# A spectral mixer with two token MLPs: the layers' inputs transposed by 32-column block loads and VectorE in place of TensorE

**Trace summary.** One profiled execution on the slowest core, in us unless ns is written; L12 is line 12 of the kernel. 1 busy time (PEld: TensorE's weight loads), 2 busy tenths in 40 slices (PEclk: granted clock), 3 DMA queues, 4 the chain that ended last, 5 costly groups with the idle time before them and its releaser, 6 DMA issues.

```text
span 1462.5 us, 21812 instructions
## 1 busy us (share of the span) xinstructions
PE 1400.5 (96%) x8784; PEld 1231.1 (84%) x8784; DVE 752.5 (51%) x1385; ACT 518.3 (35%) x943; POOL 355.3 (24%) x286
## 2 busy tenths in 40 slices
PE   5677899999999999999999999999999999999998
PEld 1445789998888899998888899998888989898998
DVE  2653567664334458674344467674344444444443
ACT  2135444434434434433434433433432222223122
POOL 2340335551212144541222144541210000000000
PEclk8767989999999999999999999999999999999999
DMA  8956534332233332423232332423220000000000
GB/s 262 242 144 215 168 117 121 101 92 86 87 107 99 113 111 84 121 74 99 82 99 87 116 108 83 132 76 97 82 69 30 1 30 30 29 1 30 23 15 22
DMA packets 85728, 134.76 MB, mean 92 GB/s; under 512 B 10440, under 2 KB 51276, under 8 KB 85484
## 3 DMA queue, kind: packets, MB, share of 16 engines
q1 hardware_dynamic: 80476, 126.94, 29.0%
q10 hardware_dynamic: 5152, 6.42, 1.3%
HBM read 81.95 MB, written 51.38 MB: 91 GB/s over the span
## 4 chain that ended last, share of the span: by engine, by line
PE 93%; DMA 3%; issue 1%; ACT 1%; DVE 1%; POOL 1%; ACTq 0%; SPq 0%; DVEq 0%
PE all_bank L104 16%; PE all_bank L105 16%; PE all_bank L106 15%; PE all_bank L1105 13%; PE all_bank L1106 13%; PE all_bank L1107 13%; PE all_bank L1082 3%; DMA pre_in<-a_scr 2%; DMA a_scr<-pre_out 1%; PE all_bank L1018 1%; PE all_bank L1017 1%; PE all_bank L1001 1%; PE all_bank L1121 1%; PE all_bank L992 1%; PE all_bank L984 1%
## 5 line engine op out<-in xcount | busy, mean ns | idle before, releaser
L1105 PE MATMUL all_bank<-all_w_parts,all_hidden_hi 128*128 128x256 f32 x1568 | 444.6, 284 | 0.0
L1106 PE MATMUL all_bank<-all_w_parts,all_hidden_lo 128*128 128x256 f32 x1568 | 440.5, 281 | 0.0
L1107 PE MATMUL all_bank<-all_w_parts,all_hidden_hi 128*128 128x256 f32 x1568 | 440.1, 281 | 0.0
L669 ACT ACTIVATE all_hidden_hi<-all_bank 128x512 fp32r<-128x512 f32 (+1 forms) x400 | 236.1, 590 | 534.1 <-PE all_bank L106 533.8
L873 DVE SCALAR_TENSOR_TENSOR all_hidden_lo<-all_bank,all_hidden_hi 128x512 fp32r<-128x512 f32 (+1 forms) x400 | 270.4, 680 | 294.6 <-ACT all_hidden_hi L669 293.5
L104 PE MATMUL all_bank<-all_turned_lo,all_w_parts 128*128 128x512 f32 (+1 forms) x800 | 314.3, 393 | 2.6 <-DVE all_turned_lo L867 2.6
L105 PE MATMUL all_bank<-all_turned_hi,all_w_parts 128*128 128x512 f32 (+1 forms) x800 | 313.8, 392 | 0.0
L106 PE MATMUL all_bank<-all_turned_hi,all_w_parts 128*128 128x512 f32 (+1 forms) x800 | 313.3, 392 | 0.0
L1105 PEld LDWEIGHTS all_bank<-all_w_parts,all_hidden_hi 128*128 128x128 f32 x1568 | 295.4, 188 | 1.3 <-issue 0.3
L1106 PEld LDWEIGHTS all_bank<-all_w_parts,all_hidden_lo 128*128 128x128 f32 x1568 | 295.7, 189 | 0.8
L1107 PEld LDWEIGHTS all_bank<-all_w_parts,all_hidden_hi 128*128 128x128 f32 x1568 | 295.6, 189 | 0.0
(11 more groups left out here) (110 smaller groups left out, 1417.0 us busy)
## 6 DMA issues: line engine op xcount, KB each, us to landing
all_chunks<-tokens_scr SPq DMA_DIRECT2D x24, 512.0 KB, 4.5
out_y<-all_chunks SPq DMA_DIRECT2D x24, 512.0 KB, 3.0
all_in<-in_x SPq DMA_DIRECT2D x42, 224.0 KB, 3.0
a_scr<-all_out SPq DMA_DIRECT2D x42, 224.0 KB, 2.2
all_in<-a_scr SPq DMA_DIRECT2D x42, 224.0 KB, 3.4
c_scr<-all_out SPq DMA_DIRECT2D x42, 224.0 KB, 2.6
all_in<-c_scr SPq DMA_DIRECT2D x42, 224.0 KB, 3.2
tokens_scr<-all_out SPq DMA_DIRECT2D x42, 224.0 KB, 2.2
```

The lines of the kernel that those rows point to most:

```text
L669: act.activation(hidden_hi[:, m, 0:w], ring[e % 4][:, 0:w], ACT.Relu).then_inc(hi_done, 1)
L1105: pe.matmul(to, hidden_hi[:, m, token], lo, start=m == 0, stop=False)
L1106: pe.matmul(to, hidden_lo[:, m, token], hi, start=False, stop=False)
L1107: done = pe.matmul(to, hidden_hi[:, m, token], hi, start=False, stop=m == M - 1)
```

**Old kernel.**

| what | value |
|---|---|
| time, median of 3 runs | 1464.7 us (1461.19 to 1465.75) |
| time of the profiled execution | 1464.32 us |
| its span | 1462.5 us |
| TensorE (PE) busy | 1400.5 us, 96% |
| TensorE weight loads (PEld) busy | 1231.1 us, 84% |
| VectorE (DVE) busy | 752.5 us, 51% |
| ScalarE (ACT) busy | 518.3 us, 35% |
| GpSimd (POOL) busy | 355.3 us, 24% |
| PE share of the chain that ended last | 93% |
| DMA packets | 85728 with 134.76 MB; under 512 B 10440 |
| PE busy in 220 to 340, 340 to 1340, 1340 to 1463 us | 120.00, 1000.00 and 117.18 us |

**Reference program.**

```python
def _attn_ref(x, filt_r, filt_i):            # x: 4 x 3136 x 256
    X = np.fft.rfft(x, axis=1)
    Y = X * (filt_r + 1j * filt_i)[None, :, :]
    return np.fft.irfft(Y, n=x.shape[1], axis=1).astype(np.float32)

def _moe_ref(x, U, V, w_ch1, w_ch2):         # U: 3136 x 32, V: 32 x 3136, w: 256 x 1024 and 1024 x 256
    h = x.transpose(0, 2, 1) @ U @ V
    u = x + h.transpose(0, 2, 1)
    ch = np.maximum(u @ w_ch1, 0.0) @ w_ch2
    return (u + ch).astype(np.float32)

def _moe2_ref(x, g_ln, w_ch1, w_ch2):
    mu = np.mean(x, axis=-1, keepdims=True)
    var = np.mean((x - mu) ** 2, axis=-1, keepdims=True)
    xn = (x - mu) / np.sqrt(var + 1e-06) * g_ln
    ch = np.maximum(xn @ w_ch1, 0.0) @ w_ch2
    return (x + ch).astype(np.float32)

def reference(...):
    return _moe2_ref(_moe_ref(_attn_ref(x, filt_r, filt_i), ...), ...)
```

**Patch.** Both transposes leave TensorE. A chunk in row order is stored to a scratch in DRAM (512 KB), loaded again by eight transfers as 32-partition strips of 32-column blocks (runs of 128 bytes, 4,096 of them for a full chunk) into `blocks`, and VectorE transposes the 32 x 32 blocks of it into the bank of PSUM, two instructions a chunk. ScalarE's and VectorE's work on the bank follows as before, two places later for x (place 6) and one place later for u (place 13). The token mixing of most chunks moves from place 9 to place 0 of the same step, and the loads of their tokens to place 8 of the step before. Chunk 2 and the first chunks of batches 1 to 3 are mixed at place 9 as before, stored at place 11 and loaded at place 12. In batch 0, the filters come in three portions instead of two halves, the loads of weights and V stand later, and the preparation of V stands behind the last Fourier stage instead of ahead of it.

```diff
+def mixed_late(c):
+    return c == 2 or (c < CHUNKS - 1 and c % PER_BATCH == 0)
+
+def mixed_early(c):
+    return c < CHUNKS and not mixed_late(c)
...
+TURN = {e[:2]: n for n, e in enumerate(e for e in ENTRY if e[0] in "ux" and e[2] == 0)}
...
-HALVES = ((0, PAIRS // 2), (PAIRS // 2, PAIRS))
+PORTIONS = ((0, 3), (3, 8), (8, PAIRS))
...
+    turn_scr = {x: nc.dram_tensor(f"{x}_scr", [CHUNK, D], F32).ap() for x in "ux"}
...
-        xn = mem.sb("xn", [128, NT, D])
+        xn, blocks = mem.sb("xn", [128, NT, D]), mem.sb("blocks", [128, KB, CHUNK])
...
         @block.sync            # batch 0
                 load_f(0)
                 load_w(1)
                 all_stored(PAIRS)
-                for i in range(4):
-                    load_a(i)
+                for i in range(PAIRS):
                     if i >= 2:
                         load_w(i)
-                load_f(1)
+                    load_a(i)
+                    if i == 2:
+                        load_f(1)
+                    if i == 5:
+                        load_f(2)
+                    if i == 7:
+                        sp.wait_ge(tail_cleared, 2)
+                        load_raw(0)
+                    if i == 9:
+                        load_raw(1)
                 sp.dma_start(v_raw[:], V).then_inc(v_loaded, 16)
                 sp.dma_start(gains[:], gain.rearrange("(k p) -> p k", p=128), allow_slow_non_contiguous=True).then_inc(gains_loaded, 16)
-                for i in range(4, PAIRS):
-                    load_w(i)
-                    load_a(i)
-                    if i == 4:
-                        sp.wait_ge(tail_cleared, 2)
-                        load_raw(0)
-                    if i == 8:
-                        load_raw(1)
...
+            def store_turn(x, c):
+                n = tiles(c)
+                if x == "u":
+                    sp.wait_ge(pair_taken, SUM["mix", c, n // 2 - 1] + 1)
+                else:
+                    sp.wait_ge(xn_ready, NT * c + n)
+                if c:
+                    sp.wait_ge(blocks_taken, KB * (TURN[x, c - 1] + 1))
+                source = tokens[c % 4] if x == "u" else xn
+                sp.dma_start(turn_scr[x][0:n * 128].rearrange("(i p) d -> p i d", p=128), source[:, 0:n, :]).then_inc(turn_stored[x], 16)
+
+            def load_blocks(x, c):
+                n, w = TURN[x, c], tiles(c) * 128
+                sp.wait_ge(turn_stored[x], 16 * (c + 1))
+                wait(sp, blocks_taken, KB * n)
+                for k in range(KB):
+                    for a in range(4):
+                        column = 128 * k + 32 * a
+                        sp.dma_start(blocks[32 * a:32 * a + 32, k, 0:w].rearrange("r (b c) -> r b c", c=32),
+                                     turn_scr[x][0:w, column:column + 32].rearrange("(b r) c -> r b c", r=32)).then_inc(blocks_loaded, 16)
...
             load_tokens(0)
+            load_tokens(1)
+            store_turn("u", 0)
+            load_blocks("u", 0)
...
                     c = t + 1
-                    first_of_batch = c % PER_BATCH == 0 and c < CHUNKS - 1
-                    if c < CHUNKS and p == (7 if first_of_batch else 4 if c == 2 else 1):
-                        if first_of_batch:
-                            all_out_stored(3 * PAIRS * (c // PER_BATCH))
+                    if mixed_early(c + 1) and p == 8:
+                        load_tokens(c + 1)
+                    if mixed_late(c) and p == 7:
                         if c == 2:
                             sp.wait_ge(late_split, 2 * M)
+                        else:
+                            all_out_stored(3 * PAIRS * (c // PER_BATCH))
                         load_tokens(c)
+                    if t and p == 1:
+                        load_blocks("x", t - 1)
+                    if c < CHUNKS and p == (2 if mixed_early(c) else 11):
+                        store_turn("u", c)
+                    if c < CHUNKS and p == (8 if mixed_early(c) else 12):
+                        load_blocks("u", c)
+                    if t < CHUNKS and p == PLACES - 1:
+                        store_turn("x", t)
                     if t and p == PLACES - 1:
                         store_tokens(t - 1)
...
         @block.vector
+            def turn(x, c):
+                w = tiles(c) * 128
+                dve.wait_ge(blocks_loaded, 16 * 4 * KB * (TURN[x, c] + 1))
+                for k in range(KB):
+                    e = ENTRY[x, c, k]
+                    wait(dve, lo_done, e - 3)
+                    dve.transpose(ring[e % 4][:, 0:w], blocks[:, k, 0:w]).then_inc(filled, 1)
+                    dve.wait_ge(filled, e + 1)
+                    dve.sem_inc(blocks_taken, 1)
+
             def rest_of_turned(x, c):
                 w = tiles(c) * 128
+                turn(x, c)
...
                     if t < CHUNKS:
                         rest_of_hidden("a", t, 2 * p)
                         rest_of_hidden("a", t, 2 * p + 1)
+                    if mixed_early(t + 1) and p == 0:
+                        mix(t + 1)
                     transform(g + p)
-                if t:
-                    rest_of_turned("x", t - 1)
                 for i in range(4):
+                    if t and i == 2:
+                        rest_of_turned("x", t - 1)
...
-                    if t + 1 < CHUNKS and p == 2:
+                    if mixed_late(t + 1) and p == 2:
                         mix(t + 1)
                     transform(g + 8 + p)
-                if t + 1 < CHUNKS:
-                    rest_of_turned("u", t + 1)
                 for i in range(4):
+                    if t + 1 < CHUNKS and i == 1:
+                        rest_of_turned("u", t + 1)
...
         @block.tensor          # batch 0
-                pe.wait_ge(const_loaded, 32)
+                pe.wait_ge(w_4_split, 1)
+                for i in range(PAIRS):
+                    pe.wait_ge(c_split, i + 1)
+                    wait(pe, rows_copied, i - 1)
+                    last_stage(0, i, bank[i % 2], a_part_hi[i % A_PARTS], a_part_lo[i % A_PARTS])
+                pe.wait_ge(const_loaded, 16)
                 pe.wait_ge(v_loaded, 16)
                 for k in range(PER_BATCH + 1):
                     if k >= 2:
                         pe.wait_ge(v_split, k - 1)
                     block_of = slice(k * CHUNK, min((k + 1) * CHUNK, N))
-                    pe.matmul(bank[6 + k % 2][:, 0:block_of.stop - block_of.start], copies[0:RANK, :], v_raw[:, block_of],
+                    pe.matmul(bank[2 + k % 2][:, 0:block_of.stop - block_of.start], copies[0:RANK, :], v_raw[:, block_of],
                               start=True, stop=True).then_inc(v_replicated, 1)
-                pe.wait_ge(w_4_split, 1)
-                for i in range(PAIRS):
-                    pe.wait_ge(c_split, i + 1)
-                    wait(pe, rows_copied, i - 1)
-                    last_stage(0, i, bank[i % 2], a_part_hi[i % A_PARTS], a_part_lo[i % A_PARTS])
+                    if k == 1:
+                        replicate_t(0)
                 pe.wait_ge(v_split, PER_BATCH + 2)
-                replicate_t(0)
...
-            def turn(x, c, source):
-                for k in range(KB):
-                    e = ENTRY[x, c, k]
-                    bank_free(e)
-                    for i in range(tiles(c)):
-                        done = pe.transpose(ring[e % 4][:, i * 128:(i + 1) * 128], source[:, i, k * 128:(k + 1) * 128], ident[:])
-                    done.then_inc(filled, 1)
-
...
             mix(0)
-            pe.wait_ge(pair_taken, 2)
-            turn("u", 0, tokens[0])
...
+                    if mixed_early(t + 1) and p == 0:
+                        mix(t + 1)
                     transform(g + p)
-                if t:
-                    pe.wait_ge(xn_ready, NT * (t - 1) + tiles(t - 1))
-                    turn("x", t - 1, xn)
...
-                    if t + 1 < CHUNKS and p == 1:
-                        if (t + 1) % PER_BATCH == 0 and t + 1 < CHUNKS - 1:
+                    if mixed_late(t + 1) and p == 1:
+                        if t + 1 != 2:
                             pe.wait_ge(t_split, 2 * ((t + 1) // PER_BATCH + 1))
                         mix(t + 1)
                     transform(g + 8 + p)
-                if t + 1 < CHUNKS:
-                    pe.wait_ge(pair_taken, SUM["mix", t + 1, tiles(t + 1) // 2 - 1] + 1)
-                    turn("u", t + 1, tokens[(t + 1) % 4])
```

More of the change, by code:

```diff
@@ L160, in count_sums @@
     for t in range(CHUNKS + 1):
+        order += [("mix", t + 1, i) for i in range(2) if mixed_early(t + 1) and 2 * i < tiles(t + 1)]
         order += [("a", t, i) for i in range(2) if t < CHUNKS and 2 * i < tiles(t)]
-        order += [("mix", t + 1, i) for i in range(2) if t + 1 < CHUNKS and 2 * i < tiles(t + 1)]
+        order += [("mix", t + 1, i) for i in range(2) if mixed_late(t + 1) and 2 * i < tiles(t + 1)]
         order += [("b", t - 1, i) for i in range(2) if t and 2 * i < tiles(t - 1)]
```

(40 more changed lines are left out.)

12 lines of the change are left out of this document (5 added, 7 removed).

**Effect.** The kernel needs nearly the same time, 0.32% more.

| kernel | median | lowest to highest | executions |
|---|---|---|---|
| before | 1463.61 us | 1460.59 to 1466.47 | 21 |
| after | 1468.08 us | 1463.82 to 1474.01 | 21 |

The ratio of after to before is 1.0032, with a 95% interval of 1.0021 to 1.0043: slower by 0.3%. The profiled execution of after took 1463.82 us (span 1461.9 us), and it is the fastest of its 21; so the profile shows where 40 us of gain went, but not the last 4 us between the medians.

What follows compares the result with a forecast made beforehand. TensorE was taken to bound the kernel from about 200 us on. 1464.7 - 44 (turns) + 11 (head trip) - 2 (batch 0's order) + 6 (late-mixed chunks) + 5 (end) = 1441 us, 8 times in 10 between 1418 and 1476.

Steps and rivals of the forecast that it cites:

- What TensorE is spared: All turns, 48 full and two halves: about 0.9 us each leaves TensorE, 44 us removed.
- VectorE stays under 60% busy: VectorE over the whole kernel: gains about 70 us of work and remains below 60% busy.
- Short runs: Block loads of each turn: 128-byte runs at 30 to 50 ns, 4,096 over 16 engines taking 8 to 13 us, hidden.
- The way named for a slower kernel: Runs cost 84 ns, loads over 21 us, TensorE held about 2 us a step beyond the gain: 1490 us; slower 0.21.
- The head: Before the first layer: chunk 0's store and block loads +11 us; V's preparation +3 and batch 0's load order -5: -2.
- The late-mixed chunks: Four chunks with one place between store and use: VectorE stalls, TensorE by 1 to 2 us each, +6 us.
- The end: Last half chunk: its round trip delays the last layer, +5 us.
- Given back is what nothing hides: Whole kernel: only unhidden trips cost time, at the head +11 and -2, four late-mixed chunks +6, end +5 us.

**Why the prediction was wrong.**

The forecast was 1441 us, faster, with a range of 1418 to 1476 us; measured were 1468.1 us against 1463.6, slower by 0.3% (0.2 to 0.4). The time lies inside the range, but the direction is wrong.

**The main cause.** The gain on TensorE is real: its busy time fell from 1400.5 to 1359.9 us, and a steady step became 1.76 us shorter. It was given back because eight of the 49 turns have too little work, or none, to hide the trip through DRAM, and because VectorE, ScalarE and SyncE, which work in order, pass such a wait on to whatever stands behind it. With those eight turns (u of chunks 0, 1, 2, 6, 12 and 18, x of the last two chunks) done by TensorE again, and the last two rounded in their old place, the kernel took 1423.5 us, ratio 0.973 to the kernel before. With the stores and block loads left out of all turns it took 1432.7 us, so they cost 35 us in all.

**What TensorE is spared: forecast 44 us, right in kind, too large.** 0.9 us a turn was forecast and 0.88 measured. But with no trip at all steps 1 to 23 became 34.4 us shorter and not 40: TensorE was idle for 3.8 us there, 1.6 of them for VectorE's additions ahead of the mixing's new place and 2.2 for ScalarE's copies and the turned operands, which follow VectorE's transposes (0.74 us each). Another 2 us are not explained. "VectorE stays under 60% busy" was true (56%) and no answer to that.

**Short runs: forecast 30 to 50 ns each and 8 to 13 us for the loads of a turn, or 84 ns as the way to a slower kernel; both too dear.** An added packet took 17 ns on average. With runs of 2 KB in place of 128 bytes, in the same eight transfers, the kernel took 1464.1 us, 4 us less, and 7 ns of one DMA engine's time were spared for each packet that was gone. Chunk 0's trip, with nothing to hide it, is long for another reason: 2.9 us for the store, 3.6 us for eight issues one behind the other on SyncE, 2.2 us for the landing, 3.2 us for VectorE's and ScalarE's part. The way named for a slower kernel didn't happen: in four steady steps near the end (19 to 22) TensorE is busy without a gap, even with twice the block loads.

**The head: forecast +11 for the trip and -2 for batch 0's new order, measured about +8 and -8.** With the new order of batch 0 alone the kernel took 1456.6 us against 1463.0, and the first layer started 7.7 us sooner; V's preparation behind the last Fourier stage had been priced as a loss of 3 us in it. The trip made the way from the mixing of chunk 0 to the first layer 8.4 us longer (14.1 against 5.7). Both terms were off, and their errors are favourable; this isn't where the prediction failed.

**Step 0: no term, measured +5.** Step 0 took 51.8 us against 46.6. The eight issues for u(1) stand in SyncE's queue, 4.1 us long, ahead of a 1 MB load and of stores for which ScalarE waits. With u(0) and u(1) given back to TensorE the step took 46.7 us and the kernel 1452.9 us; with every block load done twice, so with eight more issues there, the step took 56.5 us, another 4.7 more. No run moved these issues alone, so how much of the 5 us is the queue's order and how much the DMA engines' sharing with the load stays open. My first reading, that VectorE's splitting of the last matrix stood in the way, fell: with those splits behind the turn the kernel took 1468.4 us, no less than the changed one.

**The late-mixed chunks (2, 6, 12 and 18): forecast +6 for four, measured +12.** "VectorE stalls there and TensorE by 1 to 2 us each" left out what follows from the stall. With the four given back to TensorE the kernel took 1455.9 us, 12 us less; with chunk 2 alone 1462.0 us, 6 less. At chunk 2 VectorE stood for 6.2 us and ScalarE for 10.8; TensorE was idle for 2.9 us for a part of the Fourier filter that stood behind them and for 1.9 us for VectorE's addition, and its clock went to 1.2 GHz twice behind these waits, for 3.4 us each.

**The end: forecast +5, measured +15. This is the largest error.** From step 24 on the kernel took 67.3 us against 52.2. Two causes share it. The trip of x(24) was priced, but by its length alone, and that of x(23) not at all: TensorE waited 4.5 us for x(23) and 8.9 us for x(24), and x(24)'s block loads were issued 2.4 us after its store had landed, behind another store in SyncE's order. With these two turns given back to TensorE the kernel took 1459.1 us, 9 less. The other cause had no term: x is taken at place 6 instead of 4, behind additions, and the last chunk has only two tiles, so nothing covers it. With all trips left out the end still took 7.7 us more than before the change, and with all turns by TensorE, but rounded at place 6, 4.6 us more; with the eight turns given back and the old place for the last two it took 52.2 us again.

The step that failed is thus "Given back is what nothing hides": the list of such places was short of step 0, and for the end and the late chunks it held the trip's own length and not the in-order queues around it. Sum of the profile: head +0.3, step 0 +5.2, steps 1 to 23 -21.1, end +15.1, together -0.6 us within rounding, which is the difference of the two spans. The medians differ by +4.5 us, because the profiled execution was the fastest of 21. Where the other 4 us fall is not settled. Some of them may lie in batch 0, ahead of the trip: this profile mixes chunk 0 at 128.3 us, and two kernels with the same batch 0 whose profiled executions were near their medians do so at 130.4 and 131.5 us.

**What to carry to other kernels.**

Work moved off the bounding engine through a round trip is won only where the pipeline has that much slack. Write down for each use where it becomes ready and where it is needed, the first, the last, the shortened and the exceptional ones apart, and keep the old way for those: here 41 of 49 moved turns, with batch 0's new order (0.5% alone), gave 2.7%, and all 49 gave less than nothing. Price a trip as store, issues one by one, landing and the wait behind whatever stands ahead in the issuing queue, and read an in-order engine's idle time before the trip's consumer as a delay of everything behind it.

**What was unexpected of the hardware.**

- A load of 64 KB in 512 runs of 128 bytes landed in 2.4 us, one in 32 runs of 2 KB in 2.1 us; its issue on SyncE took 0.49 against 0.42 us. Eight in a row cost more by their issues (3.6 to 4.6 us) than by their bytes. The Trainium skill's page "DMA: Bandwidth & Descriptors", in its section "Specifications", puts the smallest transfer at line rate at 512 B. These runs agree in direction only: a short run cost some 7 ns of one DMA engine more, and that bound nothing here. In its section "Anatomy of one DMA — SWDGE (gpsimd) path" the Trainium skill gives a transfer that GpSimd issues a fixed part of about 2 us; SyncE issues these, and their landings of 1.8 us at 32 KB and 2.4 us at 64 KB are near that.
- VectorE's 32 x 32 block transpose of 128 x 512 fp32 from the on-chip memory into a bank of PSUM took 0.74 us, about what its subtraction over the same bank takes (0.68).
- Stretches at 1.2 GHz came with pauses of TensorE of a few us: behind waits of 2.9, 1.9 and 4.5 us one of 3.4 us each, and from within a wait of 8.9 us one of 10.2 us. From step 24 on, idle for 17.8 of 67 us, the granted clock was 0.90 in the changed kernel, and 0.99 in the kernel with eight turns by TensorE.
